# Attention into a gated MoE and a gated layer: tables of the tokens' bias moved to GpSimd, and the gate's logits summed for six chunks at a time

**Profile.** One profiled execution on the slowest core, in us unless ns is written; L12 is line 12 of the kernel. 1 busy time (PEld: TensorE's weight loads), 2 busy tenths in 40 slices (PEclk: granted clock), 3 DMA queues, 4 the chain that ended last, 5 costly groups with the idle time before them and its releaser, 6 DMA issues.

```text
span 852.6 us, 14924 instructions
## 1 busy us (share of the span) xinstructions
PE 827.1 (97%) x5277; PEld 754.1 (88%) x5277; DVE 345.7 (41%) x689; ACT 301.5 (35%) x739; POOL 147.8 (17%) x139
## 2 busy tenths in 40 slices
PE   7899997799999999998999999999999999999998
PEld 6788885699999999997889889988988898898888
DVE  6979997733225332234341134035113402420320
ACT  6587784343336433333222123022212302221220
POOL 6667671222222222211000000000000000000000
PEclk8899999899999999999999999999999999999999
DMA  8678852422234222211000100100010011000000
GB/s 258 199 241 258 256 191 75 139 93 84 72 102 182 93 83 74 86 57 43 1 1 19 55 1 10 47 19 0 18 55 0 0 38 36 0 18 18 1 1 37
DMA packets 29034, 63.15 MB, mean 74 GB/s; under 512 B 4786, under 2 KB 17358, under 8 KB 28992
## 3 DMA queue, kind: packets, MB, share of 16 engines
q1 hardware_dynamic: 24224, 52.71, 19.3%
q0 software_dynamic: 3584, 9.46, 3.4%
q10 hardware_dynamic: 1184, 0.45, 0.2%
HBM read 49.62 MB, written 14.56 MB: 75 GB/s over the span
## 4 chain that ended last, share of the span: by engine, by line
PE 81%; DVE 2%; issue 0%; DMA 0%; ACT 0%; POOL 0%; POOLq 0%
PE bank L1287 78%; PE bank L1280 1%; PE bank L1330 1%; DVE row_hot L1000 1%; DMA xg<-x_tok,order 0%; DVE col_hot L997 0%; PE bank L1184 0%; POOL xg L561 0%; DVE xn_lo L1118 0%; DVE xg_lo L1025 0%; ACT xn_hi L758 0%; DVE place L988 0%; ACT xg_hi L697 0%; PE bank L1267 0%; ACT o_sb L783 0%
## 5 line engine op out<-in xcount | busy, mean ns | idle before, releaser
L1287 PE MATMUL bank<-xn_hi,ffn_hi 128*128 128x512 f32 x432 | 168.6, 390 | 2.7 <-DVE xn_lo L1118 2.7
L1287 PE MATMUL bank<-xn_hi,ffn_lo 128*128 128x512 f32 x432 | 168.9, 391 | 0.0
L1287 PE MATMUL bank<-xn_lo,ffn_hi 128*128 128x512 f32 x432 | 168.8, 391 | 0.0
L1137 DVE TENSOR_TENSOR prod<-silu,bank 128x512 f32<-128x512 f32 x72 | 49.5, 687 | 281.5 <-ACT silu L771 281.5
L771 ACT ACTIVATE silu<-bank 128x512 f32<-128x512 f32 x72 | 43.1, 598 | 221.3 <-PE bank L1287 221.3
L1287 PEld LDWEIGHTS bank<-xn_hi,ffn_hi 128*128 128x128 f32 x432 | 81.5, 189 | 19.7 <-issue 2.9
L1287 PE MATMUL bank<-ffn_hi,hh 128*128 128x384 f32 x288 | 97.1, 337 | 0.0
L1287 PEld LDWEIGHTS bank<-xn_hi,ffn_lo 128*128 128x128 f32 x432 | 81.5, 189 | 17.0
L1287 PEld LDWEIGHTS bank<-xn_lo,ffn_hi 128*128 128x128 f32 x432 | 81.4, 188 | 16.9
L1287 PE MATMUL bank<-ffn_hi,hl 128*128 128x384 f32 x288 | 96.3, 335 | 0.0
L1287 PE MATMUL bank<-ffn_lo,hh 128*128 128x384 f32 x288 | 96.3, 334 | 0.0
(11 more groups left out here) (164 smaller groups left out, 1297.6 us busy)
## 6 DMA issues: line engine op xcount, KB each, us to landing
rk_in<-rk_t SPq DMA_DIRECT2D x24, 448.0 KB, 4.4
rkn_in<-rk_n SPq DMA_DIRECT2D x24, 384.0 KB, 4.6
ffn_raw<-ffn_w SPq DMA_DIRECT2D x12, 576.0 KB, 3.7
w_raw<-w SPq DMA_DIRECT2D x16, 384.0 KB, 4.3
y_in<-y_tok SPq DMA_DIRECT2D x6, 770.0 KB, 4.5
v_in<-v_n SPq DMA_DIRECT2D x24, 192.0 KB, 4.0
x_tok<-x_sb SPq DMA_DIRECT2D x24, 192.0 KB, 2.3
out<-o_sb SPq DMA_DIRECT2D x24, 192.0 KB, 1.9
```

The costliest lines, as they stand in the source:

```text
L1137: v.tensor_tensor(prod[f % 2][:], silu[f % 2][:], ps_v[f % 2], ALU.mult).then_inc(prod_ready, 1)
L1287: last = pe.matmul(dst, left[a], right[b2], start=first and n == 0, stop=end and n == 2)
```

**Starting point.**

- median of 3 runs: 852.02 us (849.21 to 852.63)
- the profiled execution's own time, and its span: 855.29 us, 852.6 us
- TensorE busy (share of the span): 827.1 us (97%)
- VectorE busy: 345.7 us (41%)
- ScalarE busy: 301.5 us (35%)
- GpSimd busy: 147.8 us (17%)
- mean TensorE clock granted, of full speed: 0.984
- attention, from the first masked scores to the last turn: 13.95 us to 139.4 us

**Task.**

```python
def reference(...):
    # r, k, v: (4, 8, 768, 48); a linear attention with a decayed state
    for t in range(S):
        kt, vt, rt = (k[:, :, t], v[:, :, t], r[:, :, t])
        cur = np.einsum('bhd,bhe->bhde', u[None] * kt, vt)
        y[:, :, t] = np.einsum('bhd,bhde->bhe', rt, state + cur)
        state = w[None, :, :, None] * state + np.einsum('bhd,bhe->bhde', kt, vt)
    x = y.transpose(0, 2, 1, 3).reshape(3072, 384)
    # top-1 mixture of 8 experts; the gate has a bias by the token's modality (0 or 1)
    logits = x @ w_gate + modality_bias[modality_id]
    e_idx = np.argmax(logits, axis=1)
    ...
    out[mask] = gate_w[mask, None] * (np.maximum(x[mask] @ w1[e], 0.0) @ w2[e])
    # RMS norm and a gated layer of width 1536
    return (silu(xn @ w_gate2) * (xn @ w_val)) @ w_out
```

**Modification.** Five things are changed. The table of the tokens' bias (the cast of the modality, two comparisons, two products, one sum) goes from VectorE to GpSimd, one step in each of the chunks 1 to 5 of batch 0, after GpSimd's products for the next chunk. The fill of `ones_b` goes to GpSimd, ahead of the first chunk. The casts `causal_b` and `iota_b` go to ScalarE, in the chunks 2 and 3 of batch 0. The four parts of each chunk's logits are kept in SBUF for all 24 chunks, and VectorE sums them for the six chunks of a batch in one operation, in chunk 1 of the next batch; for the last batch it sums five chunks after the last batch's rounds, and the last chunk by itself from PSUM. The waits of ScalarE for `lg_ready` before it writes the parts are gone.

```diff
--- before.py
+++ after.py
@@ -127,6 +127,7 @@
 
         logits = ExitStack()
         sb("before_logits", [P, FFC * FW + FFC * FW // 2], F32, logits)
+        part_lg = sb("part_lg", [P, NT, NP, E], F32, logits)
         top = sb("top", [P, NT], F32, logits)
         is_top = sb("is_top", [P, NT, E], F32, logits)
         best = sb("best", [P, NT], F32, logits)
@@ -180,7 +181,6 @@
         r_decay, k_decay = rk_decay[:, 0], rk_decay[:, 1]
         tail = sb("tail", [P, NP, 2, D], F32, att)
         turn_gate = sb("turn_gate", [PR, NP, XW], F32, att)
-        part_lg = [sb(f"part_lg{i}", [P, NP, E], F32, att) for i in range(2)]
         rk_in = [sb(f"rk_in{i}", [PR, 2, NP, P], F32, att) for i in range(IN)]
         rkn_in = [sb(f"rkn_in{i}", [P, 2, NP, 2, D], F32, att) for i in range(IN)]
         v_in = [sb(f"v_in{i}", [P, NP, 2, D], F32, att) for i in range(IN)]
@@ -249,6 +249,10 @@
         order_ready = sem("order_ready")
         odds_ready = sem("odds_ready")
         odds_exp = sem("odds_exp")
+        ones_ready = sem("ones_ready")
+        marks_ready = sem("marks_ready")
+        token_step = sem("token_step")
+        bias_ready = sem("bias_ready")
         raw_ld = sems("raw_ld", EQ)
         w_high = sem("w_high")
         w_split = sem("w_split")
@@ -528,6 +532,26 @@
             for x in (state[0], state[1], kd[0], kd[1]):
                 nc.gpsimd.memset(x[:], 0.0).then_inc(zeros, 1)
             wait(pool, zeros, 4)
+            nc.gpsimd.memset(ones_b[:], 1.0).then_inc(ones_ready, 1)
+
+            def token_setup(c):
+
+                if c == 1:
+                    pool.wait_ge(token_ld, 16 * 3)
+                    nc.gpsimd.tensor_copy(modality_f[:], modality_i[:, :, 0]).then_inc(token_step, 1)
+                if c == 2:
+                    pool.wait_ge(token_step, 1)
+                    for m in range(2):
+                        last = nc.gpsimd.tensor_scalar(is_m[:, m, :], modality_f[:], float(m), None, ALU.is_equal)
+                    last.then_inc(token_step, 1)
+                if c in (3, 4):
+                    m, dst = ((0, bias_t), (1, bias_1))[c - 3]
+                    pool.wait_ge(token_step, 2)
+                    nc.gpsimd.tensor_tensor(dst[:], is_m[:, m, :].unsqueeze(2).to_broadcast([P, NT, E]),
+                                            bias_b[:, m, :].unsqueeze(1).to_broadcast([P, NT, E]), ALU.mult).then_inc(token_step, 1)
+                if c == 5:
+                    pool.wait_ge(token_step, 4)
+                    nc.gpsimd.tensor_tensor(bias_t[:], bias_t[:], bias_1[:], ALU.add).then_inc(bias_ready, 1)
 
             def bonus_products(b, c):
 
@@ -547,6 +571,8 @@
                     nc.gpsimd.tensor_tensor(kd[p][:, :, :, 0:D], rkn_in[c % IN][:, 1], tail[:], ALU.mult).then_inc(kd_ready, 1)
                     if ahead(b, c, 1):
                         bonus_products(b, c + 1)
+                    if isinstance(b, int) and b == 0:
+                        token_setup(c)
 
             wait(pool, u_ld, 16)
             bonus_products(0, 0)
@@ -578,6 +604,7 @@
             for h in range(IDS):
                 t = slice(h * NT // IDS, (h + 1) * NT // IDS)
                 at = NO_TOKEN // P - t.start
+                pool.wait_ge(marks_ready, 2)
                 pool.wait_ge(cols_ready, h + 1)
                 nc.gpsimd.tensor_tensor(id_hot[:, t, 0, :], col_hot[:, t, :],
                                         iota_b[:, at:at - NT // IDS:-1].unsqueeze(2).to_broadcast([P, NT // IDS, NG]),
@@ -649,8 +676,7 @@
                 for i in range(2):
                     last = nc.scalar.activation(x_sb[p][:, :, i, :], ps_x[:, :, i * HALF:i * HALF + D], ACT.Copy)
                 if not isinstance(g, int) or g < NT - 1:
-                    wait(act, lg_ready, g - 1)
-                    last = nc.scalar.activation(part_lg[p][:], ps_x[:, :, PR:XW], ACT.Copy)
+                    last = nc.scalar.activation(part_lg[:, bass.ds(g, 1), :, :], ps_x[:, :, PR:XW].unsqueeze(1), ACT.Copy)
                 last.then_inc(x_ready, 1)
 
             def half_diagonal(b, c):
@@ -686,9 +712,12 @@
                     if ahead(b, c, 1):
                         half_diagonal(b, c + 1)
                     leave_y(g, p)
+                    if isinstance(b, int) and b == 0 and c in (2, 3):
+                        dst, src = ((causal_b, causal_f), (iota_b, iota))[c - 2]
+                        nc.scalar.activation(dst[:], src, ACT.Copy).then_inc(marks_ready, 1)
 
             rounds(act, batch, B)
-            act.wait_ge(lg_ready, NT)
+            act.wait_ge(lg_ready, B + 1)
             leave_x(NT - 1, (NT - 1) % 2, B, 0)
 
             def tile_high():
@@ -807,22 +836,6 @@
             dve.wait_ge(inverse_ready, 1)
             dve.wait_ge(decays_ready, 1)
 
-            def token_setup():
-                v.memset(ones_b[:], 1.0)
-                v.tensor_copy(causal_b[:], causal_f)
-                v.tensor_copy(iota_b[:], iota)
-
-                dve.wait_ge(token_ld, 16 * 3)
-                link(v.tensor_copy(modality_f[:], modality_i[:, :, 0]))
-                for m in range(2):
-                    last = v.tensor_scalar(is_m[:, m, :], modality_f[:], float(m), None, ALU.is_equal)
-                link(last)
-                for m, dst in ((0, bias_t), (1, bias_1)):
-                    last = v.tensor_tensor(dst[:], is_m[:, m, :].unsqueeze(2).to_broadcast([P, NT, E]),
-                                           bias_b[:, m, :].unsqueeze(1).to_broadcast([P, NT, E]), ALU.mult)
-                link(last)
-                link(v.tensor_tensor(bias_t[:], bias_t[:], bias_1[:], ALU.add))
-
             def scale_rk(b, c):
                 g = b * NC + c
                 wait(dve, rk_ld[c % IN], loads(b, c, 1))
@@ -843,8 +856,8 @@
                 v.tensor_tensor(am[p][:, 0, 0:DN], ident.unsqueeze(1).to_broadcast([P, DN, P]),
                                 bonus[:, 0:DN, 0:1].to_broadcast([P, DN, P]), ALU.mult).then_inc(diagonal_0, 1)
 
-            def sum_logits(g, parts):
-                v.tensor_reduce(lg[:, bass.ds(g, 1), :], parts.rearrange("p a e -> p e a").unsqueeze(1),
+            def sum_logits(g, n):
+                v.tensor_reduce(lg[:, bass.ds(g, n), :], part_lg[:, bass.ds(g, n), :, :].rearrange("p t a e -> p t e a"),
                                 AX_X, ALU.add).then_inc(lg_ready, 1)
 
             def then(ins):
@@ -884,7 +897,8 @@
             def early_choice(c):
 
                 if c == 1:
-                    dve.wait_ge(lg_ready, EARLY)
+                    dve.wait_ge(lg_ready, B - 1)
+                    dve.wait_ge(bias_ready, 1)
                     bring_bias(early, EARLY)
                     dve.wait_ge(step, 1)
                     find_top(early, EARLY)
@@ -900,6 +914,7 @@
                     dve.wait_ge(step, 5)
                     choose(early, EARLY)
                 if c == 5:
+                    dve.wait_ge(ones_ready, 1)
                     dve.wait_ge(ranks_ps, 1)
                     v.memset(upto[:, 0:1], 0.0)
                     v.tensor_tensor_scan(upto[:, 1:], one, ps_total, 0.0, ALU.mult, ALU.add).then_inc(step, 1)
@@ -937,13 +952,11 @@
                     last.then_inc(z_ready, 1)
                     if ahead(b, c, 1):
                         half_diagonal(b, c + 1)
-                    if c or not first:
-                        wait(dve, x_ready, g)
-                        sum_logits(g - 1, part_lg[1 - p][:])
+                    if c == 1 and not first:
+                        wait(dve, x_ready, NC * b)
+                        sum_logits(NC * (b - 1), NC)
                     if last_batch:
                         early_choice(c)
-                    if first and c == 2:
-                        token_setup()
 
             scale_rk(0, 0)
             scale_rk(0, 1)
@@ -955,9 +968,12 @@
             dve.wait_ge(causal_ready, 1)
             rounds(dve, batch, B)
 
+            dve.wait_ge(x_ready, NT - 1)
+            sum_logits(EARLY, NC - 1)
             dve.wait_ge(x_ps, NT)
-            sum_logits(NT - 1, ps_x[:, :, PR:XW])
-            dve.wait_ge(lg_ready, NT)
+            v.tensor_reduce(lg[:, NT - 1:NT, :], ps_x[:, :, PR:XW].rearrange("p a e -> p e a").unsqueeze(1),
+                            AX_X, ALU.add).then_inc(lg_ready, 1)
+            dve.wait_ge(lg_ready, B + 1)
             bring_bias(late, NC)
             dve.wait_ge(step, 7)
             find_top(late, NC)
@@ -992,6 +1008,7 @@
             then(v.tensor_scalar(row_i[:], place_i[:], P - 1, None, ALU.bitwise_and))
             v.tensor_copy(col_b[:], col_i[:])
             then(v.tensor_copy(row_f[:], row_i[:]))
+            dve.wait_ge(marks_ready, 2)
             for h in range(IDS):
                 t = slice(h * NT // IDS, (h + 1) * NT // IDS)
                 v.tensor_tensor(col_hot[:, t, :], iota_b[:, 0:NG].unsqueeze(1).to_broadcast([P, NT // IDS, NG]),
@@ -1187,6 +1204,8 @@
             ranks = ps_rank.rearrange("p (e t) -> p e t", e=E)
 
```

(2 more changed lines are left out.)

**Forecast.** The prediction took the attention's chunks to run at the pace of TensorE and VectorE, so microseconds won there count at the end. 852.0 - 5.9 (token setup) - 0.5 (logits) = 845.6 us, range 842.5 to 849.5.

**After the run.** Change in run time: -0.65%.

The changed kernel took 846.41 us (median of 6 runs, 844.60 to 847.43), against 852.20 us for the kernel before in as many runs beside it (849.21 to 854.37). The ratio is 0.9935 with a 95% interval of 0.9913 to 0.9958, so it is faster by 5.8 us, or 0.65%. The profiled execution took 846.57 us, with a span of 844.4 us and a mean granted clock of 0.994.

The account below looks back on a forecast made before the run.

Parts of the forecast that it names:

- The hole and the clock behind it: Batch 0, around VectorE's token setup: longer chunk distances and a halved TensorE clock, together 6.45 us, counted as 5.9.
- the second, small term: Later batches, VectorE's sums of logits: six sums replaced by one, 0.2 to 0.4 us a batch, 0.5 in all.
- 3.81 us of waiting: Batch 0, distance between two chunks' scores around the token setup: 8.65 us against 4.84 undisturbed, 3.81 more.
- 2.64 us of slow clock: Batch 0, the distance following: TensorE's clock granted at 0.50 after idling, 7.48 us, 2.64 more.
- The deduction of 0.6 us: Taken off the 6.45 us: next chunks already catch some up, and GpSimd's operations slow VectorE's a little.
- the way to the other side: GpSimd waits for modality's load or delays scaled k; TensorE idles, holes open later: near 856 us; slower by over 0.5%: 0.04.

**Why the prediction was right.**

The prediction said 845.6 us, in a range of 842.5 to 849.5; the kernel took 846.41 us, 5.8 us less than before where 6.4 were forecast. The hole and the clock behind it were read rightly; the cause of the hole's length was not, and the second, small term was wrong.

**The main cause is the hole in batch 0.** The forecast took nearly all of the gain from the token setup, one lump of small operations on VectorE in chunk 2. That was right. With the setup moved alone the kernel took 847.22 us against 852.41, 5.2 us less where this term was forecast at 5.9; with the logits changed alone it took 853.05. The stretch of three chunk distances around the lump (the distance between chunks is the time from one chunk's scores on TensorE to those of the next) shrank from 20.36 to 14.03 us with the whole change and to 14.02 with the setup's move alone.

**The forecast split it into 3.81 us of waiting and 2.64 us of slow clock, and both sizes held.** The distance that contained the lump went from 8.65 to 4.85 us, and the one behind it from 7.48 to 4.84. The clock's part was then measured nearly by itself: with the lump left in place and 15 products whose output nobody reads put into the hole on TensorE, the granted clock stayed at 1.00 in the place where it had been at 0.50 (the 1.2 GHz level, after TensorE had waited 2.38 and 1.28 us), and the kernel took 849.42 us against 851.97. So about 2.6 of the 5.8 us are the clock and not the wait (by the interval of the times 0.9 to 3.8; the three distances in the trace give 2.66).

**What the forecast did not see is why the lump was so long.** It took the hole's size from the distances, which needs no cause, and so came out right without one. It spoke of small operations to be taken off VectorE and did not ask why they took 4 us. Of the lump's 4.03 us only about 1.8 are. With the lump left on VectorE, and GpSimd merely told to wait for its end, the lump took 1.81 instead of 4.03 us, the distance 6.03 us instead of 8.65, the clock did not fall, and the kernel took 847.28 us against 851.97. The rest was time in which VectorE's casts, comparisons and two-input products stood beside a GpSimd operation of 1.00 us and ended with it: a cast took 1.02 instead of 0.21 us, two comparisons of 24 columns 0.98 instead of 0.26. The Trainium skill, page "SBUF — State Buffer", section "Who interferes with whom", says that VectorE and GpSimd share a pair of ports, that a VectorE instruction in a two-port mode and a GpSimd instruction hold it by turns for a whole instruction, that a VectorE instruction with two inputs in SBUF contends with one of GpSimd that reads SBUF, and that on trn2 a reduction never contends. The traces agree in both halves: the stretched operations are casts, comparisons and two-input products, and the reduction of the bonus takes 0.53 to 0.55 us, with GpSimd busy or not. On GpSimd the products and the sum of 192 columns take 0.51 to 0.59 us each, and the three distances in which they run are 4.85, 4.84 and 4.34 us, so TensorE does not wait for them. Of the 3.81 us of waiting, 2.62 (8.65 - 6.03) went with the one wait on GpSimd: the lump became 2.22 us shorter, and the scaling of r and k that follows it, a two-input product that GpSimd stretches too, went from 2.01 to 1.54 us. The rest, 1.2 us, is not split further; it holds what the lump costs by its own work, and 0.67 us in which VectorE waited for the product that GpSimd now made later.

**Engine or spreading.** Spread over six chunks but left on VectorE, the setup gave 849.35 us against 852.41. It kept the clock at 1.00, but some pieces still met GpSimd's operations (0.94 and 1.03 us), and five distances of batch 0 and the start of batch 1 took 25.86 us where the changed kernel takes 24.12. The intervals of the two times overlap (0.9945 to 0.9974 for the spreading, 0.9914 to 0.9962 for the setup moved alone), so what the other engine adds to the spreading, 2.1 us by the medians, is not clear of the noise and stays open.

**The term of the logits, 0.5 us, was wrong in kind.** The forecast argued that VectorE was as full as TensorE, and that every sum of 0.196 us would count partly. The replacement was even cheaper than estimated, 0.483 us for six chunks and not 0.8, and still nothing arrived: from TensorE's scores for chunk 7 (of 24, counted from 0) to the last chunk's turn the kernel took 89.56 us before and 89.83 after; with the setup moved and the old sums it was 89.97, and with the new sums alone 89.44. That is 0.12 to 0.14 us from the sums in either pairing, and in the times none (ratio 1.0022 for the sums alone, 0.9935 and 0.9938 with and without them). Nine chunks took 44.19 us before, 43.92 after and 44.22 with the new sums alone, so the 0.27 us there are not theirs. The reason is the place where a sum stood: between VectorE's product for the diagonals and its mask, which must wait for TensorE's scores. In a chunk of batch 2 the mask begins 1.25 us after the scores with the sum ahead of it, and 1.22 us after them without it, VectorE then standing idle for 0.25 us until the scores are done. From the scores of chunk 7 to the last turn VectorE's waits ahead of its masks grew from 3.2 to 7.1 us when the sums alone were changed, by more than the 1.7 us that the sums there had become shorter (3.6 to 1.9). Over the same nine chunks the masks by line, in the kernel before (busy us, mean ns, idle before and what ended it),

```profile
L921 DVE COPY_PREDICATED am<-causal,bank 128x512 f32<-128x512 uint8 x18 | 12.2, 729 | 1.4 <-ACT am L662 0.4
```

and in the kernel after,

```profile
L936 DVE COPY_PREDICATED am<-causal,bank 128x512 f32<-128x512 uint8 x18 | 12.2, 729 | 2.2 <-DVE am L856 1.2 <-ACT am L688 0.5 <-PE bank L1191 0.5
```

show the same in the changed kernel: VectorE's idle time before the masks grew from 1.4 to 2.2 us (3.2 with the sums alone changed), partly behind TensorE's own scores. So the step that failed is that each sum counts partly because VectorE is 19.30 of 20 us busy. The busy share does not tell which operations lie on the way from one chunk's scores to the next's; the sums did not lie there in the rows seen.

**The deduction of 0.6 us was about right, mostly for another reason.** The forecast took it for catching up in the next chunks and for GpSimd's operations slowing VectorE's. The third distance, in which the kernel before caught up, was 4.23 us and is 4.34 now, so only 0.1 us was caught up there. The larger piece lies in chunk 1, where GpSimd now waits for the load of the modality ahead of the next chunk's scaled k. In the kernel after:

```profile
20.85 0.90 POOL L541 CAST modality_f<-modality_i 128x24 f32<-128x24 int32 x1 [1.65 <-DMA modality_i<-modality]
21.71 0.99 POOL L571 TENSOR_TENSOR kd<-rkn_in,tail 128x384 f32<-128x384 f32 x1
...
23.93 1.00 POOL L564 TENSOR_TENSOR ruk<-ru,rkn_in 128x384 f32<-128x384 f32 x1
...
24.96 0.55 DVE L850 TENSOR_REDUCE bonus<-ruk 128x8 f32<-128x384 f32 x1 [0.43 <-POOL ruk L564]
...
25.43 2.02 DVE L843 TENSOR_TENSOR rkt<-rk_in,rk_decay 112x1024 f32<-112x1024 f32 x1
```

GpSimd's products are then late one after the other, VectorE's reduction of the bonus waits for them, the scaling of r and k (2.02 us beside GpSimd) ends at 27.45, and TensorE waits 0.34 us for it with the scores of chunk 4, which begin at 27.50.

The kernels with this wait need 16.12 and 17.26 us from the scores of chunk 1 to those of chunk 4, with the early clock high and low; those with neither this wait nor pieces of the setup there need 15.74 to 15.76 and 16.63 to 16.83. Like with like, that is 0.4 to 0.6 us more. It is the mild form of the way to the other side that the forecast named, GpSimd waiting for the modality's load. No run moved that wait to a later chunk, so its price is read from the traces only.

**What stays open.** With GpSimd held in chunk 3, the part from the scores of chunk 7 to the last turn took 88.29 us, and with 24 products whose output nobody reads 88.13, 0.9 to 1.8 us less than in the other profiles (89.18 to 89.97). Each is one profiled execution. No run here tells why. All of the readings by trace rest on one execution for each kernel.

**What to carry to other kernels.**

A lump of small operations on a busy engine can cost more than its length when TensorE waits for it: here 4.03 us of lump cost 3.81 us of waiting and 2.6 us of clock behind it. Before moving such a lump, see whether another engine's operation stretches it; operations of 24 columns that take as long as the 1.00 us operations of the neighbour beside them are the sign, and one wait placed on GpSimd did here most of what moving the lump does (4.7 us by the medians, 4.1 by the ratio, where the whole change brings 5.8). And before counting a freed operation as a gain, look at what its engine does next: if that is a wait for TensorE, as ahead of the masks here, the freed time only makes the wait longer, though the engine is 96% busy.

**What the runs showed of the hardware that was not expected.**

- VectorE's casts, comparisons and two-input products that begin while a GpSimd operation runs stretch to about its end, whatever their own size: a cast of 128x128 took 0.16 to 0.21 us alone and 0.76 to 1.04 beside GpSimd, two comparisons of 24 columns 0.26 and 0.98, a product of 192 columns 0.34 and 1.04. GpSimd's products are stretched in turn, from 1.00 to 1.86 us in the hole. Reductions kept their 0.20 and 0.53 us, and the masks, which read PSUM, their 0.73. For the ports and the reductions this is what the Trainium skill says on the page named above; its size in a tuned kernel is what surprised.
- The half clock behind a hole of 2.38 and 1.28 us lasted into the next chunk: it was granted at 0.50 from about 36 to about 42.5 us, with TensorE busy all the while from 37 us on, and then rose. Products whose output nobody reads, put into the hole, kept it at 1.00; 15 of them delayed the next scores by about 0.3 us (scaled r and k ready at 36.26, scores at 36.59), 24 of them by 1.7.
- An early stretch at 0.50, near 12 to 18 us, came in five of the eight profiled executions in full, with 6.94 to 7.15 us from the scores of chunk 1 to those of chunk 2, and not or only for a short time in the other three, with 5.40 to 5.60 us. It moves the start of the scores of chunk 2 by some 1.6 us and that of chunk 4 by about 1.0 us (15.74 and 15.76 us from the scores of chunk 1 without it, 16.63 to 16.83 with it, in kernels that have nothing else moved there), more than the logits' part of this change is worth.
